# Attention and two gated MLPs on one core: ring loads, splits and sums issued at other places

## The diff under test

Four things. In the sync queue, the first five ring loads stand after 28, 30, 32, 34 and 37 prepared parts instead of 31, 34, 37, 40 and 42. On ScalarE, the first split of the output stage of passes 0 to 4 is made in unit 9 instead of 6, and the second after the last chain copy instead of in unit 9. On VectorE, the same two splits, the sums s2_sum(p, 0) and s2_sum(p, 1) and the first two sums of the next pass's inputs move: both x sums, s2_sum(p, 0) and split 1 into unit 11, split 0 into unit 9, s2_sum(p, 1) behind gated1(p, 5). And max1 of the first tile waits for the y12 store of the pass before in all passes of the second MLP, not in the first of them only.

```diff
@@ sync queue
-            for upto, n in ((31, 0), (34, 1), (37, 2), (40, 3), (42, 4)):
+            for upto, n in ((28, 0), (30, 1), (32, 2), (34, 3), (37, 4)):
                 while prepared < upto:
@@ ScalarE
-                    if u == 6:
+                    if u == 9:
                         split_part(p, 0)
-                    if u == 9:
-                        split_part(p, 1)
                 copy_chain(p, 11, 3)
+                split_part(p, 1)
                 for s in range(2, 21):
@@ VectorE, max1
                 if m == 0:
                     dve.wait_ge(split_lo_ready, last_k_pair(p - 1))
-                    if p == MLP1:
-                        dve.wait_ge(y_stored[1], DMA * p)
+                    dve.wait_ge(y_stored[1], DMA * p)
@@ VectorE, passes 0 to 4
                     if u in (5, 9):
                         tile_sums(p, (u - 5) // 4)
+                    if u == 11:
+                        s2_sum(p, 0)
+                        x_sum(p + 1, 0)
                     if u:
                         add12(p, u - 1)
                     if u and u % 2 == 0:
                         gated12(p, u // 2 - 1)
                     if p and u == 0:
                         out12(p - 1)
-                    if u == 6:
+                    if u == 9:
                         split_part(p, 0)
-                    if u == 7:
-                        s2_sum(p, 0)
-                    if u == 9:
+                    if u == 11:
+                        x_sum(p + 1, 1)
                         split_part(p, 1)
-                    if u == 10:
-                        s2_sum(p, 1)
-                    if u == (7 if attends else 10):
-                        x_sum(p + 1, 0)
-                    if u == (10 if attends else 11):
-                        x_sum(p + 1, 1)
                 add22(p, 11)
                 gated1(p, 5)
+                s2_sum(p, 1)
                 split_part(p, 2)
```

## The program it belongs to

```python
def _attn_ref(q, k, v):                      # q, k, v: (8, 8, 576, 64), nine chunks of 64
    scores = scale * np.matmul(q_c, k_c.transpose(0, 1, 2, 4, 3))
    attn = softmax of scores over the last axis
    return np.matmul(attn, v_c)

def _moe_ref(x, w_gate, w_val, w_out):       # x: (4608, 512), hidden 1536
    gate = 1.0 / (1.0 + np.exp(-(x @ w_gate)))
    return gate * (x @ w_val) @ w_out

def _moe2_ref(x, w_in, w_out):               # hidden 2048
    h = x @ w_in
    g = np.where(h >= 1, h, np.where(h <= -1, 0.0, (h + 1) ** 2 / 4))
    return g @ w_out

# reference: _moe2_ref(_moe_ref(tokens of _attn_ref))
```

## Where the time went without the edit

| | before |
|---|---|
| time, median of 3 | 1638.69 us |
| the profiled execution's own time | 1638.69 us |
| its span | 1636.9 us |
| TensorE busy | 1598.9 us (98%) |
| VectorE busy | 1121.5 us (69%) |
| ScalarE busy | 783.8 us (48%) |
| GpSimd busy | 536.5 us (33%) |
| mean granted TensorE clock | 0.996 of full |
| L1539, split_lo on VectorE | x234, 1023 ns each |
| L859 to L861, matmuls of the output stages | 1092 of each, 334 to 336 ns each |

### Profiler output for the unedited kernel

One profiled execution on the slowest core, in us unless ns is written; L12 is line 12 of the kernel. 1 busy time (PEld: TensorE's weight loads), 2 busy tenths in 40 slices (PEclk: granted clock), 3 DMA queues, 4 the chain that ended last, 5 costly groups with the idle time before them and its releaser, 6 DMA issues.

```text
span 1636.9 us, 29181 instructions
## 1 busy us (share of the span) xinstructions
PE 1598.9 (98%) x11176; PEld 1567.7 (96%) x11176; DVE 1121.5 (69%) x1587; ACT 783.8 (48%) x1257; POOL 536.5 (33%) x758
## 2 busy tenths in 40 slices
PE   8999997999999999999999999999999999999999
PEld 7999986999999999999999999999999999999998
DVE  5444665686786669577646679679578688588584
ACT  2222332444353435344433566575575575565563
POOL 7878866665665566466400000000000000000000
PEclk9999998999999999999999999999999999999999
DMA  8888999899999999998976878787787778878774
GB/s 274 280 297 291 312 337 329 324 331 358 350 325 350 343 326 338 356 333 327 321 283 259 279 293 286 252 308 280 250 310 273 266 297 279 282 291 265 253 284 168
DMA packets 135498, 489.50 MB, mean 299 GB/s; under 512 B 14272, under 2 KB 55744, under 8 KB 106304
## 3 DMA queue, kind: packets, MB, share of 16 engines
q1 hardware_dynamic: 109456, 421.96, 73.9%
q0 software_dynamic: 12032, 37.76, 5.9%
q10 hardware_dynamic: 13872, 27.92, 4.9%
HBM read 406.32 MB, written 81.26 MB: 298 GB/s over the span
## 4 chain that ended last, share of the span: by engine, by line
PE 81%; DMA 8%; DVE 7%; issue 2%; POOL 2%; ACT 0%; SPq 0%; ACTq 0%; DVEq 0%; POOLq 0%
PE banks L837 14%; PE banks L838 14%; PE banks L839 14%; PE banks L859 9%; PE banks L861 9%; PE banks L860 9%; DVE split_lo L1539 3%; DMA tile_in<-v_dram 3%; DMA w_out_split<-prep_early 2%; PE banks L721 2%; PE banks L723 2%; PE banks L722 2%; DVE combo_lo L1421 1%; DMA ring<-w_in_split 1%; PE banks L691 1%
## 5 line engine op out<-in xcount | busy, mean ns | idle before, releaser
L837 PE MATMUL banks<-combo_hi,ring 128*128 128x384 f32 x1512 | 514.9, 341 | 14.3 <-DMA ring<-w_in_split 13.1
L839 PE MATMUL banks<-combo_hi,ring 128*128 128x384 f32 x1512 | 507.8, 336 | 0.0
L838 PE MATMUL banks<-combo_lo,ring 128*128 128x384 f32 x1512 | 507.5, 336 | 0.0
L859 PE MATMUL banks<-split_hi,ring 128*128 128x384 f32 x1092 | 366.9, 336 | 5.8 <-DVE split_lo L1539 5.4
L861 PE MATMUL banks<-split_hi,ring 128*128 128x384 f32 x1092 | 365.1, 334 | 0.0
L860 PE MATMUL banks<-split_lo,ring 128*128 128x384 f32 x1092 | 365.0, 334 | 0.0
L837 PEld LDWEIGHTS banks<-combo_hi,ring 128*128 128x128 f32 x1512 | 285.8, 189 | 17.8 <-DMA ring<-w_in_split 14.0
L838 PEld LDWEIGHTS banks<-combo_lo,ring 128*128 128x128 f32 x1512 | 285.9, 189 | 0.0
L839 PEld LDWEIGHTS banks<-combo_hi,ring 128*128 128x128 f32 x1512 | 285.5, 189 | 0.0
L1091 ACT ACTIVATE chain<-banks 128x384 f32<-128x384 f32 x324 | 157.5, 488 | 262.4 <-PE banks L839 261.3
L1539 DVE TENSOR_TENSOR split_lo<-g,split_hi 128x768 fp32r<-128x768 f32 x234 | 238.2, 1023 | 32.0 <-ACT split_hi L1168 30.5
(11 more groups left out here) (124 smaller groups left out, 2148.0 us busy)
## 6 DMA issues: line engine op xcount, KB each, us to landing
ring<-w_out_split SPq DMA_DIRECT2D x119, 1024.0 KB, 6.1
ring<-w_in_split SPq DMA_DIRECT2D x108, 1024.0 KB, 5.5
ring<-w_in_split SPq DMA_DIRECT2D x108, 768.0 KB, 7.4
ring<-w_out_split SPq DMA_DIRECT2D x35, 512.0 KB, 6.4
tile_in<-q_k_dram ACTq DMA_DIRECT2D x43, 384.0 KB, 5.7
w_in_split<-weights SPq DMA_DIRECT2D x36, 256.0 KB, 3.9
w_in_split<-prep_early SPq DMA_DIRECT2D x36, 256.0 KB, 4.5
x_raw<-x_scratch SPq DMA_DIRECT2D x6, 1536.0 KB, 9.2
```

The lines of the kernel that those rows point to most:

```text
L837: pe.matmul(ps, w_lo, hi, start=first and k == 0, stop=False, skip_group_check=more)
L838: pe.matmul(ps, w_hi, lo, start=False, stop=False, skip_group_check=more)
L839: last = pe.matmul(ps, w_hi, hi, start=False, stop=k == 1, skip_group_check=more)
L859: pe.matmul(ps[:, j, :], w_lo, hi, start=first and k == 0, stop=False, skip_group_check=more)
```

## Timing with the edit

Run time went up by 0.67%.

The changed kernel takes 1650.42 us, median of nine runs (1643.49 to 1657.40), against 1639.65 us for nine runs of the kernel before (1633.08 to 1643.41): ratio 1.0067, 95% interval 1.0043 to 1.0091, so slower by 7 to 15 us, best estimate 11 us. The profiled execution of the changed kernel took 1653.36 us, with a span of 1651.6 us, 14.7 us above the span shown for before; so its waits are those of a run a little slower than the median.

The account below looks back on a forecast made before the run. The prediction took TensorE to bound the kernel and summed 6 + 1 + 5 + 0.5 = +12.5 us, less a little for overlapping waits, to 1650 us, 8 in 10 between 1639 and 1659 us; slower 0.72.

Parts of the forecast that it names:

- the moved splits and sums: Output stage, passes 0 to 4: VectorE, without slack, arrives 1.0 to 1.5 us later; about +5 us in five passes.
- The ring loads: Sync queue, pass 0: alternation with stores lasts five stores longer, two more units find loads late; +6 us, about 1 us clock.
- The added wait: Second MLP, later passes: y12 stores go out at about the time max1 is ready; 0 to 1 us in all.
- 1 us of clock: TensorE, pass 0: the clock falls after waits for late loads, costing about 1 us.
- 8.2 us that TensorE needs for a pair of loads: Pass 0: TensorE uses a pair of loads in about 8.2 us, while the queue delivers one in about 12.1 us.
- the pace of the stores: Sync queue, pass 0: one load alternates with two stores, about 12.1 us for each pair of loads, in both orders.
- strongest way to the other side: Pass 0 loads 7 to 15 us earlier remove most of 13.1 us waiting, VectorE's delay absorbed: about 1629 us; faster 0.12.
- a term of +7: Sync queue, pass 0: two more units find their loads late, +6 us, and about 1 us for the falling clock.
- a term of +0.5: Second MLP: the y12 store wait now in each later pass, 0 to 1 us in all, entered as 0.5.

## Looking back

### Why the total was right and two of its terms were not

The forecast was 1650 us, 11 us above the 1638.69 us it started from; measured were 1650.42 us, +11 us. The slowdown has two causes of about equal size. One is the wait that VectorE's first maximum of a pass (max1) makes for the store of y12, the output block of the pass before that is stored last: put into the kernel before by itself, in passes 6 to 10, it costs 7.5 us (ratio 1.0046, 1.0029 to 1.0064), and the changed kernel without it is no slower than before beyond the noise (1.0008, 0.9991 to 1.0026). The other is the moved splits and sums, 6.9 us by themselves (ratio 1.0042, 1.0023 to 1.0061). The ring loads, issued earlier and at other places among the stores, give back 3.8 us. The forecast had the second, missed the first, and had the third with the wrong sign.

1. The added wait, forecast at 0 to 1 us in all, costs 7.5 us. The forecast said that in passes 6 to 10 the store goes out at about the time that max1 is ready. It goes out earlier, and even so it lands later: in pass 6 of the changed kernel the store is issued at 1062.26 us, the last input of max1 from ScalarE is done at 1067.8 us, and max1 runs at 1070.12 us. What was left out is the flight, 7.9 us from the issue of the store to max1. Pass 5 was the price to multiply: the same wait already stood there and took 2.98 us, with 1.14 us of it reaching TensorE, so that five more passes give 5.7 us. In the changed kernel's profile they cost TensorE 0.98 to 2.23 us each. Counting from the issue instead of the landing is the step that failed. The store goes out right behind two ring loads of 1.75 MB together. The Trainium skill, "DMA: Bandwidth & Descriptors", section "Two DMAs through the same engine are not ordered", says that within one queue of a DMA engine descriptors start in order but are pipelined. The 7.9 us of this store of 384 KB fit that, but no run issued it ahead of the loads, so how much of its flight is theirs is not shown.

2. The moved splits and sums, forecast at about +5 us through a VectorE that is 1.0 to 1.5 us late into each output stage of passes 0 to 4, cost 6.9 us alone. In pass 1 of the changed kernel VectorE was 1.5 us late. TensorE's waits for split_lo rose from 5.4 to 12.7 us with these moves alone. This step was right in mechanism and near in size. Only its even spread over five passes was not: passes 0 to 3 wait 1.4 to 2.1 us longer each, pass 4 only 0.2 us, so slack was nil in four passes and not in the fifth.

3. The ring loads, forecast at +6 us and 1 us of clock, gave 3.8 us (ratio 0.9977, 0.9958 to 0.9995). The forecast argued that the queue falls five stores behind and that two more units of TensorE then wait. The queue does fall behind: with four stores of backlog, and each later load in its old place, loads and stores alternate to 300.6 us instead of 288.4. What this costs is small and not clear of noise: 2.5 us (ratio 1.0015, 0.9996 to 1.0033), with TensorE's waits for ring loads at 16.5 us, where three profiles without backlog have 11.1 to 13.1. The forecast priced each late unit from 8.2 us that TensorE needs for a pair of loads, a number that stands in none of its rows; between its waits for ring loads in the kernel before TensorE took 8.4 to 11.5 us, so less was left to wait for. The granted clock between 208 and 300 us was 0.91 of full with backlog and 0.93 to 0.96 in the three profiles without, in the direction of the forecast's 1 us of clock.

   The step that turned the sign is another: the forecast took the pace of the stores, 12.1 us for a pair of loads, as fixed. It was not. GpSimd turns each piece of raw weights into four parts, and where the ring loads stand among the four sets the pace. Changing only that, by one number of 42 to 41, brought a pair from 12.3 to 11.1 us, DMA traffic from 337 to 369 GB/s and the time down by 7.2 us (ratio 0.9956, 0.9938 to 0.9973). That the place sets the pace is shown. That it does so because a 1 MB ring load no longer goes ahead of the raw weights that GpSimd needs next, and of the stores that free its three buffers, is argued and not shown, since no run moved the raw loads by themselves. GpSimd's waits for the DMA of those buffers from 208 to 300 us fit it: 13.2 to 17.3 us in the four profiles with the new place, 18.0 to 23.7 us in the four with the old one.

4. The forecast's strongest way to the other side was that earlier ring loads take away most of TensorE's 13.1 us of waiting for them and VectorE's delay is absorbed, for 1629 us. It named a real gain with another cause: issued earlier, but in the old places, the loads gained nothing. And VectorE's delay was absorbed in pass 4 alone.

So the total was right by luck: a term of +7 that was -3.8 and a term of +0.5 that was +7.5 made up for each other.

### What to carry to other kernels

Price a wait on a store from its landing and not from its issue; here 7.9 us lay between them. Where an identical wait already stands in the trace, its cost there is the estimate for each copy. When a queue alternates large loads with small ones that feed a producer, don't take its pace as given: shift the large loads by one place and time it: here one place was worth 7.2 us, and issuing the first five loads earlier nothing. And before trusting a sum that came out right, time its terms one by one.

### What the runs showed of the hardware that was not expected

The 16 DMA engines were at 0.97 of their time with 337 GB/s in the kernel before and at 1.00 with 369 GB/s in the same stretch with one issue moved: a busy share near 1 did not mean that no more bytes could be moved. Nor did the same share mean the same traffic: at 0.99 the kernel with only the splits and sums moved had 346 GB/s there, the one with only the earlier ring loads 365 GB/s. In the changed kernel it was 363 GB/s.

The same VectorE instruction, split_lo of 128 x 768 float32, took 0.95 us in the output stage of pass 4, where GpSimd is idle, and 1.18 us on average in that of pass 0 of the kernel before, where GpSimd works. That the one causes the other was not tested.
